# Two buffers for the up products' results, and sums issued in another order

## The diff under test

`h_up` gets a second buffer (step parity), so the first sums and the c21 copy of step q wait for the activation of step q-2 instead of q-1. `keep_c11(q)` is issued ahead of `activate(q-1)` on VectorE. In a change, `keep_c22` is issued ahead of the weight sums and operand sums instead of behind them. Step 1 has another order on all three engines. To make room, `kv`, `den` and `x_rows` move into the attention phase's memory, at an address that the last slot of `d_ring` takes later.

```diff
-            kv, den, x_rows          # declared for the whole kernel
+            sb("to_last_slot", [P, 2 * d_model + 3 * HALF + 14 * block_cols + 8 * d_model - words])
+            kv, den, x_rows          # declared in the attention phase, behind ident
...
-        h_up = sb("h_up", [P, 2, block_cols])
+        h_up = sb("h_up", [P, 2, 2, block_cols])     # read and written as h_up[:, q % 2, ...]
...
             def keep_c21(q):                          # ScalarE
                 act.wait_ge(prod_ok, PRODS * q + 6)
-                if q > 0:
-                    act.wait_ge(g_ok, q)
+                if q > 1:
+                    act.wait_ge(g_ok, q - 1)
...
             def keep_c11(q):                          # VectorE
-                if q > 0:
-                    dve.wait_ge(g_ok, q)
+                if q > 1:
+                    dve.wait_ge(g_ok, q - 1)
...
             tap(1, 1)                                 # ScalarE
+            tap(1, 2)
             g_split(0)
+            keep_c21(1)
             keep_xT(last_pair)
             w_split(3, 0)
-            tap(1, 2)
-            keep_c21(1)
...
             clip(0)                                   # VectorE
+            normalise(last_pair, 1)
+            keep_c11(1)
             activate(0)
-            keep_c11(1)
-            normalise(last_pair, 1)
-            g_low(0)
             w_sums(3)
             keep_c22(1)
-            w_low(3, 0)
+            g_low(0)
             keep_c12(1)
             clip(1)
+            w_low(3, 0)
             for q in range(2, st.total + 1):
...
-                activate(q - 1)
                 if real:
                     keep_c11(q)
+                activate(q - 1)
                 g_low(q - 1)
...
                     xo_low(x + 1, T2)
+                    keep_c22(q)
                 if st.fresh(q + 2):
                     w_sums(q + 2)
                 if i == ff_pairs - 2 and x + 1 < LAYERS * n_blocks:
                     x_sums(x + 1)
-                if real:
+                if real and not change:
                     keep_c22(q)
...
             up_fifth(1)                               # TensorE
+            up_seventh(1)
             transpose_x(last_pair)
-            up_seventh(1)
```

More of the change, by code:

```diff
@@ L134, in build @@
         half_col = sb("half_col", [P, 1])
-        kv = sb("kv", [P, 2, 2, kv_cols])
-        den = sb("den", [S_TILE, 2, s_tiles])
-        x_rows = sb("x_rows", [S_TILE, s_tiles, 2, head_dim])
         with ExitStack() as phase:
@@ L154, in build @@
             qT_phi = sb("qT_phi", [P, 2, 2, seq_pad])
+            words = (2 * seq + 4 * seq_pad + 2 * s_tiles * (kv_cols + 2 * feat) + 5 * feat + 2 * s_tiles * (2 + feat)
+                     + 4 * seq_pad)
+            sb("to_last_slot", [P, 2 * d_model + 3 * HALF + 14 * block_cols + 8 * d_model - words])
             ident = sb("ident", [P, P])
+            kv = sb("kv", [P, 2, 2, kv_cols])
+            den = sb("den", [S_TILE, 2, s_tiles])
+            x_rows = sb("x_rows", [S_TILE, s_tiles, 2, head_dim])
             proj_ps = ps("proj_ps", [P, 3 * 512])
@@ L557, in gate @@
                     act.wait_ge(g_lo_ok, q)
-                    nc.scalar.activation(t_up[:, :, :], h_up[:, :, :], ACT.Relu, bias=half_col[:, 0:1],
+                    nc.scalar.activation(t_up[:, :, :], h_up[:, q % 2, :, :], ACT.Relu, bias=half_col[:, 0:1],
                                          scale=1.0 / 6.0).then_inc(t_ok, 1)
@@ L575, in keep_c21 @@
                 act.wait_ge(prod_ok, PRODS * q + 6)
-                if q > 0:
-                    act.wait_ge(g_ok, q)
-                nc.scalar.activation(h_up[:, 1, 0:HALF], up_ps[:, 0, 0:HALF], ACT.Copy).then_inc(tap_ok, 1)
+                if q > 1:
+                    act.wait_ge(g_ok, q - 1)
+                nc.scalar.activation(h_up[:, q % 2, 1, 0:HALF], up_ps[:, 0, 0:HALF], ACT.Copy).then_inc(tap_ok, 1)
             def keep_out(x):
@@ L812, in activate @@
                     nc.vector.scalar_tensor_tensor(out=t_up[:, :, :], in0=t_up[:, :, :], scalar=-1.0,
-                                                   in1=h_up[:, :, :], op0=ALU.add, op1=ALU.max).then_inc(g_ok, 1)
+                                                   in1=h_up[:, q % 2, :, :], op0=ALU.add, op1=ALU.max).then_inc(g_ok, 1)
                 else:
                     nc.vector.scalar_tensor_tensor(out=t_up[:, :, :], in0=t_up[:, :, :], scalar=1.0,
-                                                   in1=h_up[:, :, :], op0=ALU.min, op1=ALU.mult).then_inc(g_ok, 1)
+                                                   in1=h_up[:, q % 2, :, :], op0=ALU.min, op1=ALU.mult).then_inc(g_ok, 1)
             def g_low(q):
@@ L828, in clip @@
                     dve.wait_ge(g_lo_ok, q)
-                nc.vector.tensor_scalar(t_up[:, :, :], h_up[:, :, :], 0.0, None, ALU.min).then_inc(clip_ok, 1)
+                nc.vector.tensor_scalar(t_up[:, :, :], h_up[:, q % 2, :, :], 0.0, None, ALU.min).then_inc(clip_ok, 1)
             def keep_c11(q):
-                if q > 0:
-                    dve.wait_ge(g_ok, q)
+                if q > 1:
+                    dve.wait_ge(g_ok, q - 1)
                 dve.wait_ge(tap_ok, TAPS * q + 1)
                 dve.wait_ge(prod_ok, PRODS * q + 2)
-                nc.vector.tensor_tensor(h_up[:, 0, 0:HALF], taps[:, 0, :], up_ps[:, 1, 0:HALF], ALU.add
+                nc.vector.tensor_tensor(h_up[:, q % 2, 0, 0:HALF], taps[:, 0, :], up_ps[:, 1, 0:HALF], ALU.add
                                         ).then_inc(sum_ok, 1)
@@ L841, in keep_c22 @@
                 dve.wait_ge(prod_ok, PRODS * q + 4)
-                nc.vector.tensor_tensor(h_up[:, 1, HALF:2 * HALF], taps[:, 2, :], up_ps[:, 1, 0:HALF], ALU.add
+                nc.vector.tensor_tensor(h_up[:, q % 2, 1, HALF:2 * HALF], taps[:, 2, :], up_ps[:, 1, 0:HALF], ALU.add
                                         ).then_inc(sum_ok, 1)
@@ L846, in keep_c12 @@
                 dve.wait_ge(prod_ok, PRODS * q + 7)
-                nc.vector.tensor_tensor(h_up[:, 0, HALF:2 * HALF], taps[:, 1, :], up_ps[:, 1, 0:HALF], ALU.add
+                nc.vector.tensor_tensor(h_up[:, q % 2, 0, HALF:2 * HALF], taps[:, 1, :], up_ps[:, 1, 0:HALF], ALU.add
                                         ).then_inc(sum_ok, 1)
```

## What the kernel has to compute

```python
def _attn_ref(q, k, v, w_phi):                       # (4, 8, 576, 64), 128 features
    def phi(x):
        proj = np.einsum('bhsd,df->bhsf', x, w_phi)
        proj = proj - np.max(np.abs(proj), axis=-1, keepdims=True)
        return np.concatenate([np.exp(proj), np.exp(-proj)], axis=-1)
    q_p, k_p = (phi(q), phi(k))
    kv = np.einsum('bhsf,bhsd->bhfd', k_p, v)
    z = np.sum(k_p, axis=2)
    num = np.einsum('bhsf,bhfd->bhsd', q_p, kv)
    den = np.einsum('bhsf,bhf->bhs', q_p, z)[..., None] + 1e-06
    return (num / den).astype(np.float32)

def _moe_ref(x, w_in, w_out):                        # x (2304, 512), w_in (512, 2048)
    h = x @ w_in
    g = np.where(h > 0.0, h, np.exp(np.minimum(h, 0.0)) - 1.0)
    return g @ w_out

def _moe2_ref(x, w_in, w_out):
    h = x @ w_in
    return (h * np.clip(h + 3.0, 0.0, 6.0) / 6.0) @ w_out
```

## Where the time went without the edit

| | |
|---|---|
| median of 3 | 998.4 us (997.58 to 999.42) |
| the profiled execution's own time, and its span | 999.27 us, 997.5 us |
| TensorE (PE) busy | 985.1 us, 99%; granted clock 1.0 |
| VectorE (DVE), ScalarE (ACT), GpSimd (POOL) busy | 54%, 41%, 12% |
| an activation on VectorE, `activate` in layer 2 (L815) | 1.759 us |
| a rounding on ScalarE, `g_hi` (L565) | 1.488 us |
| two up products in the chain of waits (L1031 x12) | 2.08 to 2.11 us |
| TensorE's wait for a ScalarE copy (L572) | 0.7 us, once |
| TensorE's wait for c22 between 300 and 345 us, and between 590 and 640 us | 0.3 us, 1.7 us |

### Its profile

How to read it: one execution, slowest core, us unless ns; L and a number is a source line. 1 busy time by engine, 2 the same in 40 slices (tenths; PEclk the granted TensorE clock), 3 DMA queues, 4 the chain that set the end, 5 groups by cost and what they waited for, 6 DMA issues and landing times.

```text
span 997.5 us, 15776 instructions
## 1 busy us (share of the span) xinstructions
PE 985.1 (99%) x6354; PEld 929.1 (93%) x6354; DVE 535.3 (54%) x630; ACT 411.2 (41%) x554; POOL 118.0 (12%) x83
## 2 busy tenths in 40 slices
PE   8999999999999999999999999999999999999998
PEld 8999999998899999999999989999999999999997
DVE  5566666665757644355353577665643335333332
ACT  2444445554553533324332346445443334433322
POOL 1221275550000110001100011000110000100000
PEclk9999999999999999999999999999999999999999
DMA  2322221255575675445363434765874653637311
GB/s 76 103 68 71 71 70 46 65 212 201 204 270 212 273 282 225 162 186 201 147 233 139 178 138 153 266 245 223 314 277 177 265 194 156 231 125 288 133 69 64
DMA packets 43573, 174.92 MB, mean 175 GB/s; under 512 B 21376, under 2 KB 21504, under 8 KB 31232
## 3 DMA queue, kind: packets, MB, share of 16 engines
q1 hardware_dynamic: 43360, 174.11, 46.8%
q10 hardware_dynamic: 160, 0.07, 0.0%
HBM read 123.31 MB, written 50.86 MB: 175 GB/s over the span
## 4 chain that ended last, share of the span: by engine, by line
PE 93%; DVE 3%; ACT 1%; DMA 1%; issue 1%; SPq 0%; ACTq 0%; DVEq 0%
PE out_ps L1057 39%; PE up_ps L1031 34%; PE kv_ps L967 7%; PE num_ps L990 6%; PE proj_ps L942 5%; PE qT_ps L979 1%; PE qT_ps L1000 1%; DMA qk_raw<-qk 1%; DVE g_lo L820 0%; ACT g_hi L565 0%; DMA w_twice<-w_phi 0%; DVE t_up L812 0%; DVE u L724 0%; DVE row_max L716 0%; ACT t_up L553 0%
## 5 line engine op out<-in xcount | busy, mean ns | idle before, releaser
L1031 PE MATMUL up_ps<-xo_hi,w_ring 128*128 128x384 f32 x1344 | 375.5, 336 | 4.3 <-DVE h_up L842 2.4
L1057 PE MATMUL out_ps<-g_hi,d_ring 128*128 128x512 f32 (+1 forms) x1536 | 332.2, 338 | 0.0
L1057 PEld LDWEIGHTS out_ps<-g_hi,d_ring 128*128 128x128 f32 x1536 | 253.1, 188 | 26.8
L1031 PEld LDWEIGHTS up_ps<-xo_hi,w_ring 128*128 128x128 f32 x1344 | 246.3, 188 | 10.7 <-issue 6.6
L1031 PE MATMUL up_ps<-xo_lo,w_ring 128*128 128x384 f32 x672 | 225.9, 336 | 0.0
L1057 PE MATMUL out_ps<-g_lo,d_ring 128*128 128x512 f32 (+1 forms) x768 | 198.1, 339 | 0.0
L572 ACT ACTIVATE taps<-up_ps 128x384 f32<-128x384 f32 x144 | 70.8, 491 | 199.6 <-PE up_ps L1031 198.8
L1057 PEld LDWEIGHTS out_ps<-g_lo,d_ring 128*128 128x128 f32 x768 | 131.2, 188 | 17.1
L1031 PEld LDWEIGHTS up_ps<-xo_lo,w_ring 128*128 128x128 f32 x672 | 126.2, 188 | 4.5
L820 DVE TENSOR_TENSOR g_lo<-t_up,g_hi 128x1536 fp32r<-128x1536 f32 x48 | 84.4, 1759 | 45.4 <-ACT g_hi L565 45.4
L427 POOL TENSOR_TENSOR xo_lo<-x_sum,xo_hi 128x768 fp32r<-128x768 f32 x14 | 27.7, 1982 | 570.7 <-ACT xo_hi L522 570.7
(11 more groups left out here) (76 smaller groups left out, 931.8 us busy)
## 6 DMA issues: line engine op xcount, KB each, us to landing
w_ring<-up_split SPq DMA_DIRECT2D x32, 1792.0 KB, 8.0
d_ring<-down_split SPq DMA_DIRECT2D x32, 1024.0 KB, 8.0
up_split<-w_ring SPq DMA_DIRECT2D x16, 1792.0 KB, 6.7
down_split<-d_ring SPq DMA_DIRECT2D x16, 1024.0 KB, 8.9
qk_raw<-qk SPq DMA_DIRECT2D x32, 288.0 KB, 4.3
w_raw<-w_up SPq DMA_DIRECT2D x16, 512.0 KB, 8.9
d_raw<-w_down SPq DMA_DIRECT2D x16, 512.0 KB, 6.8
v_ones<-v SPq DMA_DIRECT2D x32, 145.0 KB
```

Of the source, the lines that this page charges most:

```text
L1031: last = nc.tensor.matmul(up_ps[:, bank, 0:HALF], w_ring[:, q % RING, s, cols], o[:, b, k, :], start=(first and m == 0), stop=(m == 5), sk ...
L1057: last = nc.tensor.matmul(out_ps[:, at:at + piece.stop - piece.start], d_ring[:, q % RING, s, r, cols], g[:, q % 2, r, piece], start=(i == ...
```

## Timing with the edit

The edit cost 1.2% of the run time.

The changed kernel takes 1010.45 us (median; 1008.71 to 1010.99) against 998.91 us for the kernel before: ratio 1.0117, 95% interval 1.0105 to 1.013. It is slower by about 11.5 us; the profiled spans are 1008.4 and 997.5 us, 10.9 us apart.

A forecast was written before the change was run, and what follows sets the result against it. TensorE, busy 99% of the span at full clock, was taken to bound the kernel. The terms summed as 998.4 - 1.8 + 1.6 + 1.5 + 1.65 + 1.2 = 1002.5 us, range 998.0 to 1005.0.

The forecast's parts named there:

- This mechanism: Later steps on VectorE: c11, ready only when the second product ends, holds the activation; g_lo 1.85 us later in step 30.
- Three stalls: TensorE waiting for the later c22: 1.6 us in step 30, 1.5 us in step 26, 1.65 us more in step 6.
- change of layers: The change of layers and its neighbour: may add about 1.2 us net.
- other fresh steps keep 0.0 to 0.2 us of slack, other steps enough: All remaining steps: slack takes up the later c22, so no loss was added to the sum for them.
- hand-over: From attention, steps 0 to 2: a second buffer frees c11 from the activation before it; 1.8 us back of about 2.2.
- moved c22 at the change of layers: Wins the 1.7 us wait there, but the weight sums then stand ahead of c12: counted as nothing, perhaps a small loss.

## Afterwards

### Why the forecast had the side right and the size wrong

**The main cause of the slow-down**, of 11.5 us, is that c11 of a step (its first sum of up products) was issued ahead of the activation of the step before, on VectorE, which did the two in that order although the activation was ready first. c11 needs TensorE's second product of the new step; the activation needed nothing of that step. In step 30, of the second layer, the activation's operands were there at 700.51 us, and it started at 703.07, behind c11. VectorE stands idle for 3.76 us ahead of c11 there, where it had stood idle for 1.70 us ahead of the activation, and its queue behind that (the rest g_lo, weight rests, operand sums, c22, copy-outs) moves back by 1.88 us (in step 10, of the first layer, g_lo by 1.62 us). With that one order undone, and all else of the change kept, the kernel took 997.4 us (ratio to before 0.9988, interval 0.9979 to 0.9998); with that order alone, beside two buffers, 1014.1 us. Before it was 998.8 us in the same session. This mechanism was forecast, with a shift of 1.85 us in step 30, and it is what the runs show.

**Three stalls were sized about right.** Forecast were stalls of 1.6 us for step 30, 1.5 us for step 26 and 1.65 us more for step 6. The steps that hold them grew by 1.86 and 1.39 us, and step 6's wait for c22 went from 0.3 to 1.9 us. In step 30 the forecast let 0.3 us of slack take up a part of the shift. There was none: in the kernel before, the step that holds c22 of step 30 already took 16.05 us, where its neighbours took 15.78, and of the 1.88 us all but 0.02 came through. For the change of layers 1.2 us net were forecast, and the two steps behind it, 24 and 25, grew by 1.75 us.

**The step that failed: "other fresh steps keep 0.0 to 0.2 us of slack, other steps enough".** Fresh steps are those of a layer's first block. This left every step but 6, 26, 30 and the change of layers at no loss or nearly none. For c22 it held in most of them: the times that hold c22 of steps 3 to 5 and 27 to 29, all in the first block of a layer, grew by 0.02 us at most, and in the plain steps of layer 2, where g_lo comes 2.5 us later, c22 was later by 0.03 us at most. But the forecast held the shift against c22 alone, and not against the other work of VectorE and ScalarE that TensorE waits for, nor against c22 of step 22 (and of step 2, below).
- The copy of a finished block out of PSUM stands behind g_lo in the third step of a block, and the third part of the next down product waits for it. That step grew by 0.36 to 0.38 us in each of five blocks, 1.85 us together; TensorE's weight loads waited 2.1 us for this copy in all, and no matmul's row shows it.
- Step 22 is not fresh, but it has the operand sums of the next block and the weight sums of the next layer ahead of c22: 1.06 us. With c22 issued ahead of the operand sums, this loss was gone.
- ScalarE's rounding moved with the activation. Behind it, in step 8, stand two more roundings (of an operand and of the last fresh step's weights) and then a copy that TensorE waited 0.4 us for; that step grew by 0.63 us. Steps 16, 32 and 40, which also begin a block, did not grow.

That is 3.5 us that the sum left out. All three went with the order: with the activation first again, these steps were back at their old times within 0.05 us.

**A term that was not thought of: the clock.** Behind step 6's wait of 1.88 us the granted clock fell to half for about 3 us, and matmuls of 384 columns started 0.32 us apart instead of 0.17. It cost 1.5 us: step 7 grew by 3.14 us, of which the wait accounts for 1.6; in a run with the same wait in step 6 and the full clock behind it, step 7 took 17.90 us instead of 19.44. With c22 issued ahead of the operand sums, that wait was gone, the clock stayed full there, and the kernel took 1003.6 us (the stalls of c22 of steps 22 and 30 were gone with it).

**The hand-over gave 0.6 us instead of 1.8.** The hand-over is the stretch from attention to the feed-forward part, steps 0 to 2. The new order of step 1 wins 1.35 us up to step 2; with the old order of step 1, two buffers and c11 first won nothing there (26.64 us against 26.63). But step 2 is fresh, and c11 ahead of the activation makes TensorE wait for its c22: 0.74 us go back in step 3. With the activation first again, step 3 had its old time and the 1.5 us of the hand-over stayed; they are all that the kernel with that order gains (1.5 us of 998.8, within the interval of its ratio).

**The moved c22 at the change of layers gave nothing by itself, as forecast.** It removes a wait of 1.7 us for c22, but the sums that it passed now hold c12, and TensorE's next second product waits for that. With the activation first, steps 24 and 25 took 33.86 us against 33.87 before. Only beside the harmful order it pays: without the move these steps took 38.19 us, with it 35.62; a part of the difference is the clock, which fell there without the move.

Added up: -1.35 + 0.74 (hand-over), +3.14, 1.86 and 1.39 (steps 6, 30 and 26), 1.75 (change of layers), 1.85 + 1.06 + 0.63 (what was overlooked) make 11.1 us, where the forecast had 4.1; the median moved by 11.5 us. The 6.9 us between are the overlooked steps (3.5), the clock (1.5), the hand-over (1.2), the change of layers (0.55), and 0.1 of the three stalls.

**Still open.** Why the clock fell after the 1.9 us wait of step 6 in one kernel and, with the same wait, not in another, where it fell after step 30's, is not settled; the price of a fall was 1.5 us in both. Nothing here forecasts where it strikes.

### What to carry to other kernels

An operation that has its operands should not be put behind one that still waits for another engine: all that is queued behind it comes later by the time that the order loses, here 1.6 us in layer 1 and 1.9 to 2.5 us in layer 2 for g_lo. Whether that costs anything is settled by the slack of whoever waits: most steps here lost 0.02 us at most. A second buffer takes a wait away; it does not say that the order it allows is the better one. When an order shifts a queue by some time, hold that shift against the slack of every consumer of the queue in every kind of step, the rare ones (copy-outs, changes, first blocks) above all, and allow for the clock where TensorE would stall.

### What the runs showed of the hardware

A wait of TensorE may cost more than its length. After waits of 1.9 and 4.3 us the granted clock was at its lower level for some 3 us, which took 1.5 us more in the two cases that can be compared, while equal waits in other steps left it at 1.00.

One operation of VectorE at the change of layers took some five times as long as its like elsewhere. In the kernel before, a weight sum of 128x256 took 2.06 us there, and 0.42 us otherwise, while GpSimd subtracted two SBUF tiles:

```profile
590.33 2.06 DVE L786 TENSOR_TENSOR w_raw<-w_raw 128x256 f32<-128x256 f32 x1
592.32 0.41 DVE L788 TENSOR_TENSOR w_raw<-w_raw 128x256 f32<-128x256 f32 x1
```

```profile
590.23 1.88 POOL L427 TENSOR_TENSOR xo_lo<-x_sum,xo_hi 128x768 fp32r<-128x768 f32 x1 [112.08 <-ACT xo_hi L522]
```

The weight sum ends at 592.39, 0.28 us behind GpSimd's end at 592.11, as if it had stood still until then. The Trainium skill, "SBUF — State Buffer", section "SBUF: two separate sides", says that a VectorE operation with two SBUF inputs and a GpSimd operation that reads SBUF need the same pair of SBUF ports, which is an exclusive lock: the one that starts first keeps it for its whole instruction, and the other is blocked. The trace agrees, with 2.06 us against 0.42. Moving c22 past the sums takes no such load away at this change; c12 then stands behind it.
